# Fills moved between engines, more filling turns around the first rows, and a last tile scaled by two engines, in an attention and mixture-of-experts kernel

## The edit

At the start, four of the six fills of `q_ml` and `k_oh` go from GpSimd to the head of VectorE's program, and the load of the first head's k is issued from ScalarE's queue instead of SyncE's. Ahead of the first rows TensorE turns the identity 112 times instead of 96, behind their turning 14 times more, and the results go to another bank of PSUM. The last tile's two halves are scaled by ScalarE and by VectorE, instead of both by ScalarE.

```diff
@@ block.sync
-            load_qk(0, 0)
+
+            sp.dma_start(qk_raw[0][:, 0], q_rows[0]).then_inc(qk_loaded[0], 16)
             load_qk(0, 1)
@@ block.gpsimd
             pool.wait_ge(ident_set, 3)
-            for r in range(3):
-                pool.memset(q_ml[r][:].bitcast(F32), 0.0).then_inc(const_set, 1)
-                pool.memset(k_oh[r][:].bitcast(F32), 1.0).then_inc(const_set, 1)
+            pool.memset(q_ml[0][:].bitcast(F32), 0.0).then_inc(const_set, 1)
+            pool.memset(k_oh[0][:].bitcast(F32), 1.0).then_inc(const_set, 1)
@@ block.scalar
+            act.dma_start(qk_raw[0][:, 1], k_rows[0]).then_inc(qk_loaded[0], 16)
+
             def square(u, m):
...
-            scale_sums(all_tiles(act))
+            n = all_tiles(act)
+            act.wait_ge(tile_done, n + 1)
+            act.wait_ge(y_stored, 16 * n + 16)
+            act.activation(y[:, 0:HALF], banks[:, SUM, 0:HALF], ACT.Copy, scale=scales[:, ds(n, 1)]).then_inc(y_set, 1)
@@ block.vector
+            for r in (1, 2):
+                dve.memset(q_ml[r][:].bitcast(F32), 0.0).then_inc(const_set, 1)
+                dve.memset(k_oh[r][:].bitcast(F32), 1.0).then_inc(const_set, 1)
             dve.memset(empty_row[:], 0.0).then_inc(fill_set, 1)
...
-            set_numbers_of(all_tiles(dve))
+            n = all_tiles(dve)
+            set_numbers_of(n)
+            dve.wait_ge(tile_done, n + 1)
+            dve.tensor_scalar(y[:, HALF:DM], banks[:, SUM + 1, 0:HALF], scales[:, ds(n, 1)], None, ALU.mult).then_inc(y_set, 1)
@@ block.tensor
-            with pe.Fori(0, 12) as _:
-                for _ in range(8):
-                    pe.transpose(banks[:, 7, 0:P], ident[:], ident[:])
+            def keep_busy(n):
+                for _ in range(n):
+                    pe.transpose(banks[:, SUM, 0:P], ident[:], ident[:])
+
+            with pe.Fori(0, 14) as _:
+                keep_busy(8)
             turn_rows(0)
+            keep_busy(14)
             pe.wait_ge(table_set, 4)
```

## The computation

```python
# attention: q, k, v are (4, 12, 448, 64)
q_n, k_n = (rmsnorm(q, g_q), rmsnorm(k, g_k))
scores = scale * np.matmul(q_n, k_n.transpose(0, 1, 3, 2))
scores = scores - np.max(scores, axis=-1, keepdims=True)
attn = np.exp(scores)
attn = attn / (np.sum(attn, axis=-1, keepdims=True) + 1e-09)
x = np.matmul(attn, v)                        # then (1792, 768)
# dense layer: w_in (768, 2048), w_out (2048, 768)
r = np.maximum(x @ w_in, 0.0)
x = (r * r) @ w_out
# experts: w1 (8, 768, 1024), w2 (8, 1024, 768)
e_idx = np.argmax(x @ w_gate, axis=1)
...
for e in range(E):
    mask = e_idx == e
    h = np.maximum(x[mask] @ w1[e], 0.0)
    out[mask] = gate_w[mask, None] * eom[mask, e, None] * (h @ w2[e])
```

## Baseline

| what | us |
|---|---|
| median of 3 runs (1153.33 to 1155.95) | 1154.77 |
| the profiled execution's own time | 1155.37 |
| its span in the profile | 1153.7 |
| TensorE matmul busy (98% of the span) | 1129.1 |
| VectorE busy (55%) | 637.7 |
| ScalarE busy (54%) | 622.4 |
| GpSimd busy (37%) | 431.6 |

### One profiled run, no edit

How to read it: one execution, slowest core, us unless ns; L and a number is a source line. 1 busy time by engine, 2 the same in 40 slices (tenths; PEclk the granted TensorE clock), 3 DMA queues, 4 the chain that set the end, 5 groups by cost and what they waited for, 6 DMA issues and landing times.

```text
span 1153.7 us, 17965 instructions
## 1 busy us (share of the span) xinstructions
PE 1129.1 (98%) x5648; PEld 959.1 (83%) x5649; DVE 637.7 (55%) x970; ACT 622.4 (54%) x1020; POOL 431.6 (37%) x361
## 2 busy tenths in 40 slices
PE   7999999999999999999999999999899999999997
PEld 6666666666699999999999999999799988898996
DVE  6788888888455536554564534334514286133550
ACT  5888888888544443553345434444135375243461
POOL 6444555454345423435344522223103036103321
PEclk9999999999999999999999999999899999999999
DMA  3243222223333332234233344531536189116611
GB/s 74 64 128 88 60 60 56 53 57 91 94 110 110 110 113 93 97 109 158 82 109 102 112 161 166 181 119 49 194 142 246 55 316 362 68 55 265 254 41 55
DMA packets 118698, 140.17 MB, mean 121 GB/s; under 512 B 30739, under 2 KB 90643, under 8 KB 118656
## 3 DMA queue, kind: packets, MB, share of 16 engines
q1 hardware_dynamic: 113264, 120.81, 31.7%
q0 software_dynamic: 2800, 11.71, 2.7%
q10 hardware_dynamic: 2592, 7.12, 2.0%
HBM read 124.74 MB, written 16.17 MB: 122 GB/s over the span
## 4 chain that ended last, share of the span: by engine, by line
PE 88%; ACT 4%; DVE 3%; issue 2%; DMA 1%; ACTq 1%; SPq 0%; POOL 0%; DVEq 0%; POOLq 0%
PE banks L1308 13%; PE banks L1480 9%; PE banks L1412 7%; PE banks L1416 7%; PE banks L1419 7%; PE banks L1353 7%; PE banks L1354 7%; PE banks L1355 7%; PE banks L1293 3%; PE banks L1294 3%; PE banks L1270 3%; PE banks L1464 3%; PE banks L1466 3%; PE banks L1465 3%; ACT w_hi L812 2%
## 5 line engine op out<-in xcount | busy, mean ns | idle before, releaser
L574 POOL TENSOR_TENSOR wout_lo<-w_raw,wout_hi 128x768 fp32r<-128x768 f32 x64 | 119.3, 1864 | 270.4 <-ACT wout_hi L754 264.2
L1308 PE MATMUL banks<-prob,v_ones 112*128 112x448 f32 x384 | 167.9, 541 | 0.7 <-ACT even_raw L701 0.7
L999 DVE TENSOR_TENSOR g_raw<-g_raw 128x448 f32<-128x448 f32 x64 | 53.4, 835 | 166.0 <-ACT g_raw L764 165.9
L1412 PE MATMUL banks<-g_hi,wout_lo 128*128 128x448 f32 x384 | 144.2, 375 | 0.0
L1353 PE MATMUL banks<-xhi,win_lo 128*128 128x448 f32 (+1 forms) x384 | 141.2, 368 | 1.1 <-DVE logits L1042 1.1
L1419 PE MATMUL banks<-g_hi,wout_hi 128*128 128x448 f32 x384 | 142.0, 370 | 0.0
L1416 PE MATMUL banks<-g_lo,wout_hi 128*128 128x448 f32 x384 | 142.0, 370 | 0.0
L1354 PE MATMUL banks<-xlo,win_hi 128*128 128x448 f32 (+1 forms) x384 | 140.5, 366 | 0.0
L1355 PE MATMUL banks<-xhi,win_hi 128*128 128x448 f32 (+1 forms) x384 | 140.5, 366 | 0.0
L533 POOL TENSOR_TENSOR rrms<-ssq,neg_half 112x8 f32<-112x8 f32 x48 | 78.6, 1638 | 123.0 <-DVE ssq L933 123.0
L949 DVE TENSOR_REDUCE maxima<-banks 112x2 f32<-112x896 f32 x96 | 103.7, 1080 | 2.3 <-PE banks L1270 0.8
(11 more groups left out here) (175 smaller groups left out, 2400.3 us busy)
## 6 DMA issues: line engine op xcount, KB each, us to landing
w_raw<-in_moe_w_in_dram SPq DMA_DIRECT2D x64, 384.0 KB, 4.0
w_raw<-in_moe_w_out_dram SPq DMA_DIRECT2D x64, 384.0 KB, 4.5
w_raw<-in_moe_w_dram SPq DMA_DIRECT2D x64, 384.0 KB, 7.6
w_raw<-in_moe_w_dram SPq DMA_DIRECT2D x48, 512.0 KB, 5.8
xrow<-sorted_rows ACTq DMA_DIRECT2D x18, 386.0 KB, 3.3
qk_raw<-in_q_dram SPq DMA_DIRECT2D x48, 112.0 KB, 2.4
qk_raw<-in_k_dram SPq DMA_DIRECT2D x48, 112.0 KB, 2.3
v_ones<-in_v_dram SPq DMA_DIRECT2D x48, 112.0 KB, 2.6
```

What stands on the lines that cost most here:

```text
L574: pool.tensor_tensor(wout_lo[c % 2][:], w_raw[c % RAW][:, 1], wout_hi[c % 2][:].bitcast(F32), ALU.subtract).then_inc(w_out_low, 1)
L1308: mm = pe.matmul(weigh, v_ones[r][:, t], prob[m % 3][:, t], start=(t == 0), stop=(t == TB - 1))
L1412: pe.matmul(acc, wout_lo[r][:, cols], g_hi[r][:], start=(c == 0), stop=False)
```

## Expected

The prediction took the kernel as bound by TensorE nearly everywhere, with gains where TensorE waits: 2.6 us at routing, 0.4 at the start, 0.5 at the end, together 3.5, so 1154.8 to 1151.3 us, 8 times in 10 within 1149.6 to 1153.9.

## On the chip

Run time stayed within half a per cent, down by 0.23%.

| | kernel before | with the change |
|---|---|---|
| median, us | 1155.77 (20 runs, 1152.93 to 1158.06) | 1152.70 (20 runs, 1150.56 to 1154.70) |
| ratio of the runs, 95% interval | 1 | 0.9977 (0.9971 to 0.9983) |
| the profiled execution, us | 1155.37 | 1154.70 |
| its span, us | 1153.7 | 1153.0 |
| mean granted clock over the span | 0.994 | 0.993 |

The change gains 0.23%, which is 2.7 us. The two spans differ by 0.7 us only: the profiled execution with the change is the slowest of its twenty, so the traces are compared stretch by stretch.

The account below looks back on a forecast made before the run.

Parts of the forecast that it names:

- Twelve matmuls at 0.20 us less, and a little of the first, give 2.6 us.: Routing, behind the first rows: matmuls come every 0.23 us instead of 0.43; the 2.6 us stays, as later tiles are TensorE-bound.
- ends near 826.4, just before the rows: Routing: 14 rounds of eight turns fill TensorE for about 12.4 us, ending before the rows arrive at 826.68.
- its way to a slower kernel: Filling and turns overrun 0.5 us each, clock falls anyway, fills delay first sums 0.5 us: 1155.5 us; chance of slower 0.04.
- I expect the clock to hold: Routing: with the added turns, TensorE's granted clock no longer falls to about 0.57 behind the idle stretches.
- both idle stretches: Routing: TensorE idles after its filling until the rows at 826.68, and after turning them until 829.49; the clock falls behind these.
- The start, 0.4 us: SyncE's queue: one issue fewer (0.42 us) brings the third head's k forward by about 0.4 us.
- The four fills alone gave nothing that shows: Start: fills free GpSimd 1.7 us earlier but only lengthen a wait; VectorE has room for four before its first sum.
- The end, 0.5 us: Last tile: two scalings take 1.05 us in turn on ScalarE, about 0.55 us side by side, saving 0.5 us.

## Looking back

### Why the prediction was right, and which steps missed

It forecast 1151.3 us, 3.5 us under the 1154.8 us known then, from three sums: 2.6 us at the first tile, 0.4 us at the start, 0.5 us at the end. Measured were 1152.70 us beside 1155.77, ratio 0.9977 (0.9971 to 0.9983), or 2.7 us; measured again later, the ratio was 0.9984 (0.9974 to 0.9994), or 1.8 us. Of the 1.4 us between 1151.3 and 1152.70, 1.0 us is the kernel before, whose median over 20 runs was 1155.77 us, and not the 1154.77 of three. The forecast range was 4.3 us wide, so that the time lies in it says little of the single terms.

**Main cause.** With 14 turns of the identity behind the first rows, TensorE's granted clock no longer falls to half of full speed (the 1.2 GHz level) under the first expert tile. In four traces without these turns, the 27 matmuls from the first high-low matmul to the turning of the first hidden half took 8.99, 7.88, 7.71 and 7.92 us, with the clock low for 6.8, 3.4, 3.4 and 3.4 us. In four traces with them it took 6.26, 6.28, 6.23 and 6.24 us at full clock. The means are 8.13 and 6.25; by the traces this is the largest part of the gain. The difference lasts to the end: from the arrival of the rows to the first scaling of the last tile it was 320.32, 319.81, 318.82 and 319.03 us without these turns, and 317.43, 317.94, 317.48 and 317.55 us with them.

**The step that was mis-sized: "Twelve matmuls at 0.20 us less, and a little of the first, give 2.6 us."** The one trace read had the longest low stretch of the four. The others give 1.5 to 1.7 us, the mean of all is 1.9. By the times it is less: with the turns alone, ahead of the rows and behind them, the kernel gained 0.7 us (ratio 0.9994, 0.9986 to 1.0003). The granted clock of whole runs points to about the same: on the chip of the experiments its mean was 0.9940 in the 34 runs with the 14 turns and 0.9932 in the 90 without, and 0.0008 of 1153 us is 0.9 us of full clock. (In the trace read, the fallen clock was 0.50 from 829.49 to 835.30 us; the 0.57 of the prediction is its mean from 828 to 836 us.)

**The step that failed: the longer filling "ends near 826.4, just before the rows".** It was worked out from one trace, in which the rows came 12.73 us after the first turn. Behind 112 turns TensorE took the rows 12.25 us after the first turn at the earliest, but in the four traces with them the rows came 12.22, 12.72, 11.58 and 11.70 us after it, and were taken 0.03, 0.02, 0.67 and 0.56 us late. So the 16 added turns cost 0.3 us in the mean of these traces; this is part of why the turns gained less than forecast. The prediction named an overrun of half a microsecond only as a part of its way to a slower kernel; it came in two of four traces and was outweighed. From the arrival of the rows to the last tile, both changes of the turns together give 1.8 us (317.62 us by the mean of three traces, 319.39 by that of the three with neither).

**"I expect the clock to hold"** was right in all four traces with the 14 turns. But the step of 12 to 14 rounds ahead of the rows gained nothing that shows: with it alone the stretch was 7.88 us and the ratio 1.0001; with the 14 turns behind the rows alone it was 6.24 us, in spite of 1.1 us of idle time ahead of them. The prediction put the fall down to both idle stretches; whether the clock fell went with the one behind the rows (1.9 us). Whether the one ahead sets how long it stays low is open: the trace with 6.8 us of low clock had 2.08 us of idle time there, those with 3.4 us had none, 1.65 and 0.89.

The Trainium skill ("TensorE: Matmul & The Clock Gate", Part 4: PE-mode transpose) says that the full clock does not engage for transposes, as they don't count as busy in the same way. By that rule the turns would be useless and 1.9 us less would be gained. Here the 112 turns passed in 12.42 us, 0.111 us each, with a granted clock of 1.00, and the clock was still up behind the 14; the measurement decides against the rule for these turns.

**The start, 0.4 us**, was right in size where the warming turns ended early. With the load of the first head's k left on SyncE's queue, the first `q_hh` (the first head's q after its turn) came at 10.16, 9.96 and 10.02 us, where the third head's k ended the wait; with it on ScalarE's queue and the four fills moved it came at 9.88, 9.45 and 9.52, where TensorE's warming turns end the wait: 0.43 us by the means. Where the warming ended late (two traces with the load left, 10.57 and 10.76 us) an earlier k would have given nothing. The lead lasts: among the traces with a full clock in the filling, the first product of `prob` and v began at 28.26 and 27.88 us before, 28.50 with a late end of the warming, and at 27.46 and 27.38 us with load and fills moved. No run moved the load alone.

The four fills alone gave nothing that shows (ratio 1.0001), as said: GpSimd's first inverse root came at 4.94 us instead of 5.92, ahead of a TensorE still busy with its warming turns. VectorE had room for them: with the fills alone its first sum began at 4.16 us, before at 4.21. The whole change has 4.50, and the inverse at 5.28, because the first squares wait 0.3 us longer for q (3.84 instead of 3.54); that is not on the chain of waits.

The Trainium skill ("Trainium Kernel Development and Optimization", Key Constraints) says that issuing transfers from several engines saves only the time of the issuing sequencer. The trace agrees: the third head's k was issued at 6.61 us instead of 7.07, and the first head's k, issued 0.47 us earlier, did not let the squares begin earlier.

**The end, 0.5 us**, was right: from the first scaling to GpSimd's turnstile, the operation ahead of the last store, 0.81 us in all three traces with two engines, 1.28 to 1.29 us in the five with ScalarE alone.

**Order of the sizes.** The traces' terms add to 1.8 + 0.4 + 0.5 = 2.7 us. The times of the parts, turns alone (0.9994) and all but the turns (0.9997), multiply to 0.9991 with an uncertainty of 0.0013, which is 1.0 us; the whole gave 1.8 and 2.7 us. These agree within their intervals, but they don't settle whether the turns are worth 0.7 or 1.8 us in the mean. The times with the 14 turns behind the rows alone (0.9999, 0.9990 to 1.0008) speak for the lower figure; the whole change against all but the turns (0.9984 against 0.9997 on one chip, which is 1.5 us) speaks for the higher.

### What to carry to other kernels

A stretch at half clock in one trace is a sample, not a price: before putting what it costs into a sum, look at the same stretch in several traces of kernels that don't differ there, and take the mean. Filling turns belong into the idle time directly ahead of the work that is to run at full clock; here those further ahead bought nothing, and where the rows came early TensorE took them 0.6 to 0.7 us late. So see in several traces how early the awaited data can come before filling the whole wait. When a serial chain through a queue is shortened, look for what ends the wait next; here it was TensorE's own warming turns, 0.4 us on.

### What of the hardware was not expected

- The same work meets the low clock at other places and for other lengths in each execution. At the gate logits and just behind them it was low for 3.4 us in one trace, 6.8 us in four and 10.2 us in three, two of these of the changed kernel. TensorE is shown busy there nearly throughout, with matmuls of 16 columns: the logits took 5.11 us in one trace and 7.89 us in another. That is the longest stretch of low clock under work that is left, and the turns don't touch it. The Trainium skill ("TensorE: Matmul & The Clock Gate", Part 1) says that the number of cold matmuls varies from run to run of one kernel; the traces agree: the first matmul behind the 48 warming ones at the start, which are the same in all eight traces, began between 8.87 and 10.18 us.
- The clock can fall well behind the idle time that goes with it. In the trace with the four fills alone moved TensorE worked without a gap from 832.67 us, behind 1.94 us of idle time, its matmuls came every 0.23 us up to about 834.0, and then every 0.43 us for 3.4 us.
- The dense layer has two paces at a full granted clock. From its first Relu to its last it took 484.50 us in the trace of the kernel before and 483.29 us in that with the four fills alone moved, whose TensorE program is the same. In the slower stretches the matmuls of 448 columns came every 0.207 us, in the others every 0.203 us. What sets it wasn't tried.
